# Windowed attention in front of two MLPs: late query blocks in halves of 64 rows, each with its own 192 keys and 16 sinks

### What does this kernel compute?

```python
# q, k, v: (2, 8, 768, 64), n_sink = 4, window = 128
scores = matmul(q, k.T) / sqrt(64)
keep = (pos_k < n_sink) | ((pos_q - pos_k >= 0) & (pos_q - pos_k < window))
a = softmax(where(keep, scores, -1e9))          # sum + 1e-9
x = matmul(a, v)                                # -> (1536, 512)
h = relu(x @ w_in);  x = h * h @ w_out          # 512 -> 2048 -> 512
h = x @ w2_in                                   # 512 -> 1024
out = layernorm(h * softmax(h)) * g_ln @ w2_out # -> (1536, 512)
```

### Which lines change?

- A late block's band is 208 columns (128 + 64 + 16) instead of 272. Its 128 queries are taken as two halves of 64; half h has the 192 keys that its window can reach, and the 16 sinks. The scores of a half are one matmul in an even block and three (keys before, sinks, own keys) in an odd one.
- One mask serves even and odd late blocks. Masking, exponentials and scaling are 208 wide; GpSimd no longer gathers the sinks' probabilities.
- The transposes of a late block that hold sinks hold 48 or 112 keys beside them. They are multiplied with "mixed" value tiles, `v_mix`, which have the sinks' values and those of half a key block in the same rows.
- The weighing goes by pairs of blocks (`weigh`), and PSUM holds the result as 512 + 256 columns instead of 384 + 384; the high and low parts are taken in two steps at different times.

```diff
-BAND_WIDTH = [P, 2 * P] + LATE * [BAND]
+HQ = P // 2
+ROW_BAND = P + HQ + SINK_CAP
+TAIL = ROW_BAND - P
+BAND_WIDTH = [P, 2 * P] + LATE * [ROW_BAND]
...
-    v_sinks = att.take("v_sinks", [P, 2, LATE, P])
+    v_mix = att.take("v_mix", [P, 2, 2, 2, LATE, HEAD_DIM])
...
                 for u in range(2):
-                    for i in range(LATE):
-                        rows = HEAD_DIM * u + SINK_CAP * i
-                        sp.dma_start(v_sinks[rows:rows + SINK_CAP, b, i, HEAD_DIM * u:HEAD_DIM * (u + 1)],
-                                     v[2 * p + u, SINK_CAP * i:SINK_CAP * (i + 1), QB, :]).then_inc(v_in[b], 16)
+                    sinks = v[2 * p + u, 0:SINK_ROWS, QB, :].rearrange("(i s) d -> s i d", i=LATE)
+                    sp.dma_start(v_mix[P - TAIL:HQ, b, u, 0, :, :], sinks).then_inc(v_in[b], 16)
+                    sp.dma_start(v_mix[HQ:P, b, u, 0, :, :], v[2 * p + u, 0:HQ, 2:QB, :]).then_inc(v_in[b], 16)
+                    sp.dma_start(v_mix[0:HQ, b, u, 1, :, :], v[2 * p + u, HQ:P, 1:QB - 1, :]).then_inc(v_in[b], 16)
+                    sp.dma_start(v_mix[HQ:TAIL, b, u, 1, :, :], sinks).then_inc(v_in[b], 16)
...
-            def x_high(p):
-                act.wait_ge(pv_done, p + 1)
-                for half in range(2):
-                    nc.scalar.activation(x_rows(p, x_hi, half), ps[:, X_BANK + half, 0:HALF], ACT.Copy).then_inc(x_hi_done, 1)
+            def x_high(p, half):
+                act.wait_ge(pv_done, 2 * p + half + 1)
+                nc.scalar.activation(x_rows(p, x_hi, half), ps[:, X_BANK + half, 0:X_WIDTH[half]], ACT.Copy).then_inc(x_hi_done, 1)
...
                     for i in PIECES[n]:
-                        start = BAND_AT[i] - BAND_AT[PIECES[n][0]]
-                        key = BAND * (max(i - 1, 0) // 2) + P * (max(i - 1, 0) % 2)
-                        for u in range(2):
-                            rows = slice(HEAD_DIM * u, HEAD_DIM * (u + 1))
-                            keys = k_sb[rows, b, :, :].rearrange("d g k -> d (g k)")
-                            last = mm(ps[:, score_bank(g, u), start:start + BAND_WIDTH[i]], q_sb[rows, b, i * P:(i + 1) * P],
-                                      keys[:, key:key + BAND_WIDTH[i]], start=True, stop=True)
+                        for h in range(2):
+                            for at, key, size in key_runs(i, h):
+                                start = BAND_AT[i] - BAND_AT[PIECES[n][0]] + at
+                                for u in range(2):
+                                    rows = slice(HEAD_DIM * u, HEAD_DIM * (u + 1))
+                                    keys = k_sb[rows, b, :, :].rearrange("d g k -> d (g k)")
+                                    last = mm(ps[HQ * h:HQ * (h + 1), score_bank(g, u), start:start + size],
+                                              q_sb[rows, b, i * P + HQ * h:i * P + HQ * (h + 1)], keys[:, key:key + size],
+                                              start=True, stop=True)
...
+            def key_runs(i, h):
+                if i < 2:
+                    return [(0, 0, BAND_WIDTH[i])]
+                pair = BAND * ((i - 1) // 2)
+                if i % 2 == 0:
+                    return [(0, pair + P + HQ * h, ROW_BAND)]
+                prev = P - HQ * h
+                return [(0, pair + HQ * h, prev), (prev, pair + 2 * P, SINK_CAP), (prev + SINK_CAP, pair + P, ROW_BAND - SINK_CAP - prev)]
...
-            def weigh_key(p, j):
+            def weigh(p, m):
...
+                own = lambda j: lambda u: v_sb[:, b, u, j, :]
+                mix = lambda e, i: lambda u: v_mix[:, b, u, e, i - 2, :]
+                i = 2 * m
+                if m == 0:
+                    parts = [(own(0), 0, 0, 0, 2 * P), (own(1), 2, 0, P, P)]
+                else:
+                    parts = [(own(i - 1), 3, 1, 0, HQ), (own(i), 0, 0, HQ, P), (own(i + 1), 3, 0, 3 * HQ, HQ),
+                             (mix(0, i), 1, 1, 0, HQ), (mix(1, i), 1, 0, HQ, HQ), (mix(0, i + 1), 2, 1, P, HQ), (mix(1, i + 1), 2, 0, 3 * HQ, HQ)]
+                for n, (values, k, s, at, size) in enumerate(parts):
+                    col = P * i + at
+                    for u in range(2):
+                        chunk = (3 if m == 0 else 4) * u + k
+                        moving = pt_sb[:, m, :, :, :].rearrange("p c s q -> p (c s q)")[:, P * chunk + HQ * s:P * chunk + HQ * s + size]
+                        last = mm(ps[HEAD_DIM * u:HEAD_DIM * (u + 1), X_BANK + col // XW, col % XW:col % XW + size], values(u), moving,
+                                  start=(m != 1 and n == 0), stop=(m > 0 and n == len(parts) - 1), skip_group_check=True)
+                if m > 0:
+                    last.then_inc(pv_done, 1)
...
-            def weigh_sinks(p):
-                for i in range(2, QB):
-                    col = P * i
-                    for u in range(2):
-                        rows = slice(HEAD_DIM * u, HEAD_DIM * (u + 1))
-                        last = mm(ps[rows, X_BANK + col // HALF, col % HALF:col % HALF + P], v_sinks[:, p % 2, i - 2, rows],
-                                  pt_sb[:, QB - 1, 2 * P:3 * P], start=False, stop=True, skip_group_check=True)
-                last.then_inc(pv_done, 1)
```

More of the change, by code:

```diff
@@ L96, in build @@
     mask_second = att.take("mask_second", [P, 2 * P])
-    mask_even = att.take("mask_even", [P, BAND])
-    mask_odd = att.take("mask_odd", [P, BAND])
+    mask_late = att.take("mask_late", [P, ROW_BAND])
     distance = att.take("distance", [P, 2 * P])
@@ L104, in build @@
     keep_sinks = att.take("keep_sinks", [P, SINK_CAP])
-    v_sinks = att.take("v_sinks", [P, 2, LATE, P])
+    v_mix = att.take("v_mix", [P, 2, 2, 2, LATE, HEAD_DIM])
     probs_at = att.at
     probs = att.take("probs", [P, 2, 2, ALL_BANDS])
-    pt_sb = att.take("pt_sb", [P, QB, 512])
+    pt_sb = att.take("pt_sb", [P, NG, 8, 2, HQ])
     probs_end = att.at
-    sink_probs = att.take("sink_probs", [P, 2, 2, LATE, SINK_CAP])
     neg_max = att.take("neg_max", [P, 2, 2, QB])
@@ L280, in build @@
     E_HOME = [0, 2, 1, 3]
[L282 to L294, removed]
+    XW = 512
+    X_WIDTH = [XW, SEQ - XW]
     gen_ps = ps[:, S_BANK:S_BANK + 2, :].rearrange("p a b -> p (a b)")[:, 0:SEQ]
     gen_pt_ps = ps[:, PT_BANK:PT_BANK + 2, :].rearrange("p a b -> p (a b)")[:, 0:SEQ]
-    HQ = P // 2
     def turned_part(m, h):
-        chunks = 8 if m < NG - 1 else 7
-        src = ps[:, PT_BANK + h, 0:HQ * chunks].rearrange("p (g q) -> p g q", q=HQ)
-        dst = pt_sb[:, :, :].rearrange("p n (g h q) -> p (n g) h q", g=4, h=2)[:, 8 * m:8 * m + chunks, h, :]
+        chunks = 6 if m == 0 else 8
+        src = ps[:, PT_BANK + h, 0:HQ * chunks].rearrange("p (c q) -> p c q", q=HQ)
+        dst = pt_sb[:, m, 0:chunks, h if m == 0 else 1 - h, :]
         return dst, src
@@ L328, in build @@
     masks_ready = sem("masks_ready")
-    sinks_zero = sem("sinks_zero")
+    mix_zero = sem("mix_zero")
     warm_set = sem("warm_set")
@@ L416, in build @@
     QK_LOADS = 2
-    V_LOADS = 2 + 2 * LATE
+    V_LOADS = 2 + 2 * 4
     WARM_UPS = 6
@@ L432, in x_rows @@
     def x_rows(p, part, half):
-        start = (p // DC) * SEQ + HALF * half
-        return part[:, p % DC, start:start + HALF]
+        start = (p // DC) * SEQ + XW * half
+        return part[:, p % DC, start:start + X_WIDTH[half]]
     block = nc.Block()
@@ L454, in load_v @@
                 if p < 2:
[L455 removed]
+                    sp.wait_ge(mix_zero, 1)
                 for u in range(2):
[L457 to L460 removed]
+                    sinks = v[2 * p + u, 0:SINK_ROWS, QB, :].rearrange("(i s) d -> s i d", i=LATE)
[3 more added lines that the diff above has]
+                    sp.dma_start(v_mix[HQ:TAIL, b, u, 1, :, :], sinks).then_inc(v_in[b], 16)
             def load_first_qk():
@@ L494, in banded_loads @@
                         load_qk(p + 1)
-                    sp.wait_ge(pv_done, p - 1)
+                    sp.wait_ge(pv_done, 2 * (p - 1))
                     load_v(p)
@@ L565, in _ @@
             pool.wait_ge(pool_const, 4)
-            pool.memset(v_sinks[:, :, :, :], 0.0).then_inc(sinks_zero, 1)
+            pool.memset(v_mix[:, :, :, :, :, :].rearrange("p b u e i d -> p (b u e i d)"), 0.0).then_inc(mix_zero, 1)
             def band_mask(mask, kept):
@@ L574, in banded_attention @@
                 pool.wait_ge(setup, 6)
[L575 to L583, removed]
@@ L585, in scale_block @@
-                def scale_block(p, i):
[L587 to L594, removed]
@@ L596, in gather_sinks @@
-                def gather_sinks(p):
-                    b = p % 2
-                    for i in range(2, QB):
[L600 to L603, removed]
+                pool.wait_ge(mix_zero, 1)
+                for h in range(2):
+                    rows = slice(HQ * h, HQ * (h + 1))
+                    prev, own = P - HQ * h, HQ + HQ * h
+                    wait(pool, band_masks, 3 * h)
+                    band_mask(mask_late[rows, 0:prev], keep_b[rows, HQ * h:P])
```

(103 more changed lines are left out.)

### Where does the old version spend its time?

One profiled execution on the slowest core, in us unless ns is written; L12 is line 12 of the kernel. 1 busy time (PEld: TensorE's weight loads), 2 busy tenths in 40 slices (PEclk: granted clock), 3 DMA queues, 4 the chain that ended last, 5 costly groups with the idle time before them and its releaser, 6 DMA issues.

```text
span 474.5 us, 7447 instructions
## 1 busy us (share of the span) xinstructions
PE 461.9 (97%) x2658; PEld 371.7 (78%) x2658; DVE 330.1 (70%) x790; ACT 297.8 (63%) x624; POOL 97.1 (20%) x126
## 2 busy tenths in 40 slices
PE   7899998999999999999999999999999999999997
PEld 4666775788888887888888888888888888888885
DVE  6888886355577866667665666997669595858471
ACT  4989996545776437667675668765365646554541
POOL 3776776003431000000000200043203030000000
PEclk9999999999999999999999999999999999999999
DMA  6666674320000100110111153430000101000011
GB/s 206 220 210 223 207 278 153 132 110 0 0 1 22 44 23 22 46 44 24 45 28 40 44 161 111 118 94 28 1 0 0 46 0 46 22 24 22 24 44 44
DMA packets 17141, 34.50 MB, mean 73 GB/s; under 512 B 3920, under 2 KB 6224, under 8 KB 16976
## 3 DMA queue, kind: packets, MB, share of 16 engines
q1 hardware_dynamic: 17104, 34.03, 21.8%
HBM read 30.87 MB, written 3.15 MB: 72 GB/s over the span
## 4 chain that ended last, share of the span: by engine, by line
PE 87%; DVE 6%; ACT 3%; issue 1%; DMA 1%; POOL 1%; SPq 0%
PE ps L1602 28%; PE ps L1652 16%; PE ps L1678 13%; PE ps L1626 10%; PE ps L1584 9%; PE ps L1512 3%; PE ps L1467 3%; PE ps L1476 2%; PE ps L1661 2%; DVE probs L1024 2%; PE ps L1522 1%; ACT probs L666 1%; DMA k_sb<-in_k_t 1%; POOL probs L583 1%; DVE expo L1380 1%
## 5 line engine op out<-in xcount | busy, mean ns | idle before, releaser
L1602 PE MATMUL ps<-act_hi,w_out_hi 128*128 128x512 f32 x192 | 74.7, 389 | 0.0
L1602 PE MATMUL ps<-act_hi,w_out_lo 128*128 128x512 f32 x192 | 74.7, 389 | 0.0
L1602 PE MATMUL ps<-act_lo,w_out_hi 128*128 128x512 f32 x192 | 74.7, 389 | 0.0
L666 ACT ACTIVATE probs<-probs,neg_max 128x272 f32<-128x272 f32 (+2 forms) x96 | 46.7, 490 | 6.5 <-DVE neg_max L1024 6.5
L583 POOL TENSOR_TENSOR probs<-probs,row_inv 128x512 f32<-128x512 f32 (+1 forms) x48 | 45.7, 973 | 21.7 <-DVE row_inv L1037 21.7
L813 ACT ACTIVATE e_snaps_home<-e_snaps_home 128x512 f32<-128x512 f32 x32 | 20.1, 628 | 35.4 <-DVE e_snaps_home L1253 35.4
L1602 PEld LDWEIGHTS ps<-act_hi,w_out_hi 128*128 128x128 f32 x192 | 36.0, 188 | 7.6
L1602 PEld LDWEIGHTS ps<-act_lo,w_out_hi 128*128 128x128 f32 x192 | 36.0, 188 | 7.5
L1602 PEld LDWEIGHTS ps<-act_hi,w_out_lo 128*128 128x128 f32 x192 | 36.0, 188 | 7.4
L1678 PE MATMUL ps<-w_out_hi,ln_hi 128*128 128x512 f32 x96 | 38.3, 399 | 0.1
L1678 PE MATMUL ps<-w_out_hi,ln_lo_sb 128*128 128x512 f32 x96 | 37.5, 391 | 0.0
(11 more groups left out here) (196 smaller groups left out, 1202.2 us busy)
## 6 DMA issues: line engine op xcount, KB each, us to landing
w_out_ring<-in_w_out SPq DMA_DIRECT2D x32, 256.0 KB, 2.7
w_in_raw<-in_w_in SPq DMA_DIRECT2D x12, 512.0 KB, 3.8
w_out_raw<-in_w_out SPq DMA_DIRECT2D x8, 512.0 KB, 4.5
v_sb<-in_v SPq DMA_DIRECT2D x16, 192.0 KB, 3.5
out<-out_sb SPq DMA_DIRECT2D x12, 256.0 KB, 2.0
k_sb<-in_k_t SPq DMA_DIRECT2D x7, 408.0 KB, 6.0
q_sb<-in_q_t SPq DMA_DIRECT2D x7, 384.0 KB, 5.0
w_out_raw<-in_w_out SPq DMA_DIRECT2D x1, 2048.0 KB, 8.5
```

What stands on the lines that cost most here:

```text
L666: last = nc.scalar.activation(probs[:, b, u, cols], probs[:, b, u, cols], ACT.Exp, scale=-1.0, bias=neg_max[:, b, u, i:i + 1], accum_out=r ...
L1602: last = mm(ps[:, Y_BANK[t] + c, :], w[slot][:, c * P:(c + 1) * P], a[slot], start=(first and m == 0), stop=(final and m == 2), skip_group ...
```

### How long did it take before?

| what | value |
|---|---|
| median of 3 runs | 476.32 us (475.52 to 476.45) |
| the profiled execution: its own time | 476.31 us |
| its span in the profile | 474.5 us |
| TensorE matmuls busy | 461.9 us (97%) |
| VectorE busy | 330.1 us (70%) |
| ScalarE busy | 297.8 us (63%) |
| GpSimd busy | 97.1 us (20%) |
| data moved | 34.50 MB |

### Did it help?

The kernel now needs 0.72% more time.

| | before | changed |
|---|---|---|
| median | 476.32 us (9 runs, 475.52 to 477.36) | 479.72 us (9 runs, 477.42 to 483.13) |
| ratio | 1 | 1.0072, 95% interval 1.0043 to 1.0101 |
| profiled execution: own time, span | 476.31, 474.5 us | 483.13, 481.3 us |
| requests for the mixed or the sinks' values, a pair | 8, 32 KB | 8, about 320 KB |
| data moved | 34.50 MB | 36.94 MB |

The change made the kernel 0.7% slower. The profiled execution is the slowest of the nine, so its waits are somewhat larger than a typical run's.

The account below looks back on a forecast made before the run. TensorE's time per pair was taken to bound the stage, ScalarE next. A gain of 8 x 0.3 = 2.4 us, less perhaps 0.6 us for loads and memset, gave 476.3 - 1.8 = 474.5 us, range 469.5 to 482.5.

Parts of the forecast that it names:

- TensorE's time per pair sets the stage's length, and ScalarE is the next limit.: Stage of head pairs: nearly all of a pair's 8.95 us is back-to-back matmuls on TensorE; ScalarE is busy 11.32 of 12 us.
- The weighing takes 3.1 us instead of 3.77.: Weighing of a pair: 64 records instead of 44, at an estimated 40 ns per 64-column record, gaining 0.65 us.
- The late couples' scores take 1.30 us instead of 1.12, because four 64x64 parts run together.: Scores of an even and an odd late block: about 0.40 plus 0.90 us, adding 0.35 us a pair for two couples.
- TensorE gains 0.3 us a pair.: TensorE's net gain per pair from weighing and scores, with VectorE and ScalarE staying below it: 8 x 0.3 = 2.4 us.
- The added loads cost perhaps 0.6 us, 0.3 MB a pair.: Loads and start: some 0.3 MB more loads a pair and a larger memset at the start, perhaps 0.6 us together.
- The strongest way to the other side: the query halves do not overlap.: Late couple's scores: 1.7 us plus small records, about 1 us more a pair net, near 484 us; slower overall given 0.35.

### Why was the prediction wrong: TensorE's work fell as forecast, but the queue that issues the loads became the longer of the two?

The kernel was forecast at 474.5 us and took 479.72 us. **The main cause of the slowdown is the time that SyncE's queue needs to issue a pair's fourteen loads: it rose from 7.2 to 7.7 us before to 8.4 to 9.2 us, while the computation of a pair fell from 8.95 to 8.01 us.** The queue went from slack to bound; the keys of the next pair, and at the end the first MLP's weights, came late. With the same bytes in eleven requests instead of fourteen the kernel took 471.77 us, 1.0% under the kernel before.

Point by point:

- *"TensorE's time per pair sets the stage's length, and ScalarE is the next limit."* Right before the change, and the failed step after it. The look at what comes next took in the engines, at 73% to 98% busy, and not the queue, which was issuing for 7.2 to 7.7 of 8.95 us (80% to 86%). A stage that shrinks to 8.01 us leaves that queue next to nothing, and the change itself made its turn longer, with as many requests: eight for mixed tiles take some 0.56 us each where eight small ones took 0.46, long ones left aside. The keys, which land about 7 us after their request, had only about 0.3 us to spare before the change (an estimate from the trace before).
- *The weighing takes 3.1 us instead of 3.77.* It takes 2.94: a record of 64 or 128 columns costs 38 ns on average, where 40 ns was estimated for 64 columns and 54 ns for 128.
- *The late couples' scores take 1.30 us instead of 1.12, because four 64x64 parts run together.* 1.23 us, 38 ns a record over 32 records.
- *TensorE gains 0.3 us a pair.* It gained 0.94: 8.72 us of work became 8.01 (before: scores 3.10, transposes 1.85, weighing 3.77; after: 3.27, 1.80, 2.94), and the 0.23 us of waits in the old pair went too. With the loads of mixed tiles left out in six of the pairs, pairs followed each other 8.0 us apart, and the kernel took 473.42 us (0.9916).
- *The added loads cost perhaps 0.6 us, 0.3 MB a pair.* As a price in the old kernel this is near: the same eight requests a pair put there in place of the eight small ones cost 1.0 us (478.54 against 477.57 us). As a term of the changed kernel's sum it is far too small, because it counts bytes and leaves out the queue. The eight pairs should have gained about 7.5 us and the kernel lost 3.4, so some 11 us went elsewhere (an estimate: 8 x 0.94 + 3.40). With no requests for mixed tiles in six of the pairs the kernel took 473.42 us instead of 480.91, 7.5 us less; that is the price of all eight requests a pair, not of their added bytes. It is not the bytes: with a quarter of them in as many requests the kernel took 480.78 us. It is the requests: with fourteen a pair merged into eleven it took 471.77 us, and with four of them a pair issued by GpSimd 475.77 us.
- *The strongest way to the other side: the query halves do not overlap.* They do: the couple took 1.23 us, and without overlap it would have taken 1.7 us by the prediction's own sum. The time did end on the other side, by a way that was not named.
- The clock adds to the loss. In the changed kernel's profiled run TensorE stood 1.82 us for the keys of pair 2, a little later 2.04 us for VectorE, and ran from 24 to 36 us at a mean granted clock of 0.57, in part at 1.2 GHz; there a couple's scores took 2.19 us instead of 1.30. Of the nine timed runs the two with the full clock throughout took 477.4 and 477.6 us, the seven others 479.3 to 483.1 us. So some 2 to 6 us of a run go with the lowered clock, the waits around it included; no run here took the clock's part away by itself. It is not the main cause: the two runs at the full clock took 1.2 us more than the 476.32 us of the kernel before, where about 7.5 us less was due, so most of the 11 us above went without it.

How the sum closes: 8 pairs of 0.94 us are 7.5 us of gain. The profiled run gave back 5.7 us in waits for keys, 2.3 us in waits for VectorE, about 3.6 us in the slow stretch (an estimate: its groups of matmuls against the same groups at the full clock), and another 2.40 us at the start of the MLP, where the first tiles waited for weights: ScalarE stood 3.70 us for them, and they had been requested at 87.21 instead of 80.98 us. That is a loss of 6.5 us, and the profiled spans differ by 6.8. In a second profile of the same kernel the shares were others (2.1 us for keys, 3.2 us for VectorE, 2.85 us at the start of the MLP), at about the same time. With the mixed tiles' eight requests in place of the small ones the kernel before became 0.25% slower, and with the same loads merged into three requests fewer 0.0%: behind 8.95 us of computation the queue's time is nearly covered, behind 8.01 us it is not.

The Trainium skill, in "DMA: Bandwidth & Descriptors", section "Issuing engines are not separate DMA queues", says that the time to initiate a transfer "is usually small relative to the DMA itself". Here a request for values mostly took the queue 0.40 to 0.61 us, with single ones up to 1.6 us, and with fourteen in a row the sum, not the transfers, set the pace. The same page, in "Rules for kernel authors", advises to coalesce transfers under 64 KB. No run here tests that size: the merged requests had 192 KB and 64 KB each, and those of 16 KB stayed apart. The gain came from the issuing time; with thinner transfers in as many requests there was none.

Open: how far the waits for VectorE near 27 us come from the start's loads (moving VectorE's part of the weights' split only moved the stop), why pair 1's values moved back did not help on top of the merged requests, and what makes single requests take 1.2 us and more to issue.

### What carries over to other kernels?

Before shortening a stage, write its period beside the time that each issuing queue spends in one period, as one more engine; a queue that issues for 85% of the period allows at most a 15% shorter one, and less if its loads are needed soon after they land. Count added loads by requests on that queue as well as by bytes: here eleven requests instead of fourteen turned 0.8% slower into 1.0% faster. In this kernel's first profile two stops of TensorE of about 2 us were followed by 1.2 GHz, so a small stop can cost more than its length.

### What did the runs show of the hardware that was not expected?

- A request's issue took mostly 0.33 to 0.61 us, whatever it moved: 4 KB (0.46 us each, eight in 3.67 us), 128 KB for both heads (0.61 us), 512 KB of weights (0.33 to 0.44 us). Single ones took 1.2 to 1.8 us, in most turns of the changed kernel one or two.
- 32 records in four 64x64 parts of the array took 1.23 us, 38 ns each, 16-key records included; 28 records of 64 and 128 columns in pairs of 128x64 parts took 1.07 us, also 38 ns each. The Trainium skill's "TensorE: Matmul & The Clock Gate", section "Back-to-back issue gap", gives a floor of about 25 ns between small matmuls; the 38 ns here stand above it.
- The transfer engines carried 316 GB/s at a share of 0.94 for 24 us (merged requests) without a wait of TensorE for a load in that stretch.
